# Reordering the weight product, its PSUM bank and the slot order in the first attention window

### Which function is being tuned?

```python
# attention: q, k, v are (4, 8, 576, 64)
scores = (1 / 8) * q @ k^T                                   # per batch and head, 576 x 576
scores = where(scores >= max(scores) - tau, scores, -1e9)    # tau = 0.02
attn   = exp(scores - max(scores))
attn   = attn / (sum(attn) + 1e-9)
x      = (attn @ v) as (2304, 512)                           # tokens x (heads * 64)

# first expert: w1, w2 (512 x 1024), w3 (1024 x 1024), w_out (1024 x 512)
u = ((x @ w1) * (x @ w2) @ w3) @ w_out                       # (2304, 512)

# second expert: w_in (512 x 2048), w_out2 (2048 x 512)
h = u @ w_in
out = (h * sigmoid(h)) @ w_out2                              # (2304, 512)
```

### What was edited?

In batch 0 the products w34 leave the list of jobs. Most are cut in two halves of 12 matmuls, and a half is issued at the end of a slot (none at the end of third slots from the second head on); the first and the last three stay whole. They use bank 1, together with the second pv of a head and one early w3t, and are read out in the slot after the one that ends them. All other jobs of the window use bank 0. TensorE gets its own function for the window: the third slot of a head runs pv, scores, pv, then the transpositions of the probabilities. x's four first low parts (batch 0, first half) are subtracted on VectorE, most of them a slot later, and no longer on GpSimd. The last quarter of w2 is loaded at slot 40.

```diff
--- before.py
+++ after.py
@@ -60,17 +60,18 @@
     FIRST = 3
     LAST = SLOTS + FIRST - 1
 
-    W34_FIRST = 2
-    W34_AT = {}
-    w34_todo = [("w3t", 0, 0), ("w3t", 0, 1)]
+    W3T_AT, W34_AT = {}, {}
     for n in range(KF):
-        for e in range(2):
-            w34_todo += [("w34", n, e)] + ([("w3t", n + 1, e)] if n < KF - 1 else [])
-    for s in range(W34_FIRST, SLOTS):
-        if w34_todo and (s == 2 or s % NT != 2 or w34_todo[0][0] == "w3t"):
-            W34_AT[s] = w34_todo.pop(0)
-    assert not w34_todo
+        W3T_AT[5 * n if n > 0 else 2], W3T_AT[5 * n + 3] = ("w3t", n, 0), ("w3t", n, 1)
+    for n in range(2 * KF):
+        job = ("w34", n // 2, n % 2)
+        at_slot = 5 * (n // 2) + (3 if n % 2 == 0 else 5)
+        if n in (0, 2 * KF - 3, 2 * KF - 2, 2 * KF - 1):
+            W34_AT[{0: 4, 2 * KF - 3: 35, 2 * KF - 2: 38, 2 * KF - 1: 39}[n]] = (job, 0, KF)
+        else:
+            W34_AT[at_slot], W34_AT[at_slot + 1] = (job, 0, KF // 2), (job, KF // 2, KF)
     W2_REST = max(W34_AT) + 1
+    assert NT == 5 and KF == 8 and W2_REST == SLOTS
     SCALE = 1.0 / 8.0
     assert D == 64 and SCALE * SCALE * D == 1.0 and 2 * D == P and REM * 2 == P and B == 4
 
@@ -258,8 +259,8 @@
             while todo and done + 1 <= room:
                 done += 2 if todo[0][0] == "u" else 1
                 plan[s].append(todo.pop(0))
-            if b == 0 and s in W34_AT:
-                plan[s].append(W34_AT[s])
+            if b == 0 and s in W3T_AT:
+                plan[s].append(W3T_AT[s])
             if t == 1 and len(plan[s]) > 2:
                 plan[s][1], plan[s][2] = plan[s][2], plan[s][1]
             if t == FULL and s > 0:
@@ -270,30 +271,40 @@
     ROOM = (1.0, 1.0, 0.0, 2.0, 2.0)
     LOOP = 1
     TAIL = B
-    plans = {0: plan_window(0), LOOP: plan_window(1), B - 1: plan_window(B - 1)}
-    order = {key: [job for s in plan for job in plan[s]] for key, plan in plans.items()}
-    order[TAIL] = dense_jobs()
-    per_window = len(order[LOOP])
-    assert per_window % 2 == 0
-    before = {0: 0, LOOP: len(order[0])}
-    before[B - 1] = before[LOOP] + (B - 2) * per_window
-    before[TAIL] = before[B - 1] + len(order[B - 1])
-    place_of = {key: {job: n for n, job in enumerate(jobs)} for key, jobs in order.items()}
+    plans = {b: plan_window(b) for b in range(B)}
+
+    def w34_ends(s):
+
+        return W34_AT.get(s, (None, 0, 0))[2] == KF
+
+    def bank_order():
+
+        order = []
+        for s, jobs in plans[0].items():
+            for n, job in enumerate(jobs):
+                order.append((job, n % 2 if s < 0 else int(job in (("pv", job[1], 1), ("w3t", 0, 1)))))
+            if w34_ends(s):
+                order.append((W34_AT[s][0], 1))
+        yield 0, order
+        for b in range(1, B):
+            yield b, [(job, n % 2) for n, job in enumerate(job for jobs in plans[b].values() for job in jobs)]
+        yield TAIL, [(job, n % 2) for n, job in enumerate(dense_jobs())]
+
+    turns, used = {}, [0, 0]
+    for b_of, jobs_of in bank_order():
+        for job_of, bank_of in jobs_of:
+            used[bank_of] += 1
+            turns[b_of, job_of] = (bank_of, used[bank_of])
 
     def fixed(b):
         return isinstance(b, int)
 
     def key_of(b):
-        return b if fixed(b) and (b in plans or b == TAIL) else LOOP
-
-    def turn(b, n):
-
-        key = key_of(b)
-        n += before[key]
-        return n % 2, n // 2 + 1 + ((b - LOOP) * (per_window // 2) if key == LOOP else 0)
+        return b
 
     def job_turn(b, job):
-        return turn(b, place_of[key_of(b)][job])
+
+        return turns[b, job]
 
     def wait_job(eng, b, job):
 
@@ -479,8 +490,8 @@
             if s == -FIRST:
                 sp_start(sp)
                 continue
-            if key_of(b) == 0 and W34_AT.get(s - 1, ("",))[0] == "w3t":
-                _, i, e = W34_AT[s - 1]
+            if b == 0 and s - 1 in W3T_AT:
+                _, i, e = W3T_AT[s - 1]
                 if e == 1 and i < KF - 1:
                     sp_load_w3(sp, i + 1)
             if key_of(b) == 0 and s + 3 in W_SLOTS and W_SLOTS.index(s + 3) % 2 == 0:
@@ -681,21 +692,50 @@
             for j in range(KF // 2):
                 col = (m * KF // 2 + j) * P
                 last = nc.tensor.transpose(acc[:, j * P:(j + 1) * P], w3_row[:, col:col + P], ident[:, :])
-        elif kind == "w34":
-
-            if i == 0 and m == 0:
+        last.then_inc(job_ready[bank], 1)
+
+    def pe_w34(pe, job, begin, end):
+
+        _, i, m = job
+        bank, n = job_turn(0, job)
+        acc = acc_ps[:, bank, :]
+        if begin == 0:
+            since(pe, bank_free[bank], n - 1)
+            if m == 0 and i == 0:
                 pe.wait_ge(wo_hi_made, 4)
                 pe.wait_ge(wo_lo_made, 8)
-            cols = slice(m * DM // 2, (m + 1) * DM // 2)
-            for kt in range(KF):
-                e, part = divmod(kt, W3T_PARTS)
-                if m == 0 and part == 0:
-                    wait_read(pe, 0, ("w3t", i, e))
-                hi, lo = w3t_hi[(2 * i + e) % 3], w3t_lo[(2 * i + e) % 3]
-                for n, (w, x) in enumerate(((hi, wo_hi), (hi, wo_lo), (lo, wo_hi))):
-                    last = nc.tensor.matmul(acc[:, 0:DM // 2], w[:, part, :], x[:, kt, cols],
-                                            start=(kt == 0 and n == 0), stop=(kt == KF - 1 and n == 2))
-        last.then_inc(job_ready[bank], 1)
+        cols = slice(m * DM // 2, (m + 1) * DM // 2)
+        for kt in range(begin, end):
+            e, part = divmod(kt, W3T_PARTS)
+            if m == 0 and part == 0:
+                wait_read(pe, 0, ("w3t", i, e))
+            hi, lo = w3t_hi[(2 * i + e) % 3], w3t_lo[(2 * i + e) % 3]
+            for n, (w, x) in enumerate(((hi, wo_hi), (hi, wo_lo), (lo, wo_hi))):
+                last = nc.tensor.matmul(acc[:, 0:DM // 2], w[:, part, :], x[:, kt, cols],
+                                        start=(kt == 0 and n == 0), stop=(kt == KF - 1 and n == 2))
+        if end == KF:
+            last.then_inc(job_ready[bank], 1)
+
+    def pe_first_window(pe):
+        for s, jobs in slots(0).items():
+            sums, others = split_jobs(jobs)
+            for job in sums[:1]:
+                pe_job(pe, 0, job)
+            if not sums and tile_there(0, s - 2):
+                pe_transpose(pe, 0, s - 2)
+            early = len(others) if s < 0 else 0 if s in W3T_AT and len(others) == 1 or sums else 1
+            for job in others[:early]:
+                pe_job(pe, 0, job)
+            if tile_there(0, s + 2):
+                pe_scores(pe, 0, s + 2)
+            for job in sums[1:]:
+                pe_job(pe, 0, job)
+            if sums and tile_there(0, s - 2):
+                pe_transpose(pe, 0, s - 2)
+            for job in others[early:]:
+                pe_job(pe, 0, job)
+            if s in W34_AT:
+                pe_w34(pe, *W34_AT[s])
 
     def pe_window(pe, b):
         for s, jobs in slots(b).items():
@@ -891,9 +931,11 @@
                 act_ab_hi(act, b - 1, *late)
                 late = None
             sums, others = split_jobs(jobs)
+            if b == 0 and w34_ends(s - 1):
+                act_job(act, 0, W34_AT[s - 1][0])
             if not sums and tile_there(b, s - 2):
                 act_pt_hi(act, b, s - 2)
-            exp_first = not jobs or jobs[0][0] in ("w34", "u")
+            exp_first = not jobs or jobs[0][0] in ("w3t", "u")
             if exp_first and tile_there(b, s + 1):
                 act_exp(act, b, s + 1)
             late = act_jobs(act, b, jobs[:1], late)
@@ -1133,12 +1175,17 @@
                 dve_threshold(dve, b, s + 1)
             if tile_there(b, s):
                 dve_inverse(dve, b, s)
+            if b == 0 and w34_ends(s - 1):
+                dve_job(dve, 0, W34_AT[s - 1][0])
             for job in sums:
                 dve_job(dve, b, job)
             if tile_there(b, s - 2):
                 dve_pt_lo(dve, b, s - 2)
             for job in others:
                 dve_job(dve, b, job)
+            for batch, pair, e in x_pieces(b, s - 1) + (x_pieces(b, s) if s == LAST else []):
+                if x_lo_on_dve((batch, pair, e)):
+                    dve_x_lo(dve, pair, e)
             if key_of(b) == 0 and s - 1 in WO_SLOTS:
                 n = WO_SLOTS.index(s - 1)
                 dve.wait_ge(wo_hi_made, n + 1)
@@ -1207,6 +1254,13 @@
         dve.wait_ge(out_tile, 12 * (c * PAIRS + PAIRS - 1) + TILE_DONE[tt])
         since(dve, o_stored, 16 * TT * c)
         nc.vector.tensor_copy(o_sb[tt][:, :], out_bank(tt)).then_inc(o_copied_dve, 1)
+
+    def dve_x_lo(dve, pair, e):
+
+        dve.wait_ge(x_hi_made[e], pair + 1)
+        cols = slice(e * HALF, (e + 1) * HALF)
+        nc.vector.tensor_tensor(x_lo[:, pair, cols], x_f[:, pair, cols], x_hi[:, pair, cols].bitcast(F32),
+                                ALU.subtract).then_inc(x_lo_made[e], 1)
 
```

(10 more changed lines are left out.)

### What does the profiler show before the change?

One profiled execution on the slowest core, in us unless ns is written; L12 is line 12 of the kernel. 1 busy time (PEld: TensorE's weight loads), 2 busy tenths in 40 slices (PEclk: granted clock), 3 DMA queues, 4 the chain that ended last, 5 costly groups with the idle time before them and its releaser, 6 DMA issues.

```text
span 1075.8 us, 20729 instructions
## 1 busy us (share of the span) xinstructions
PE 1036.8 (96%) x6960; PEld 980.8 (91%) x6960; DVE 700.1 (65%) x1622; ACT 598.4 (56%) x1213; POOL 574.0 (53%) x844
## 2 busy tenths in 40 slices
PE   5888889999999999999999999999999999999998
PEld 4878788999999999999999999999998999889997
DVE  6777777777767777777777542546658665775542
ACT  6566666766666666667666433343455445554432
POOL 6566667756657657657566421234445443444342
PEclk9999999999999999999999999999999999999999
DMA  6324231212212131211211021242213512231201
GB/s 185 96 75 127 80 76 40 50 50 49 47 52 57 30 80 29 62 47 37 61 43 45 23 80 37 75 149 79 66 52 100 175 46 72 79 126 51 80 20 58
DMA packets 112007, 74.97 MB, mean 70 GB/s; under 512 B 64544, under 2 KB 96288, under 8 KB 111904
## 3 DMA queue, kind: packets, MB, share of 16 engines
q1 hardware_dynamic: 111904, 73.66, 24.7%
HBM read 55.05 MB, written 9.44 MB: 60 GB/s over the span
## 4 chain that ended last, share of the span: by engine, by line
PE 86%; DVE 6%; issue 3%; ACT 3%; POOL 1%; DMA 0%; SPq 0%; DVEq 0%; ACTq 0%; POOLq 0%
PE acc_ps L664 19%; PE tr_ps L731 15%; PE sc_ps L758 11%; PE acc_ps L676 9%; PE acc_ps L646 6%; PE sc_ps L593 6%; PE acc_ps L758 5%; PE tr_ps L607 5%; PE acc_ps L696 4%; PE acc_ps L622 3%; DVE prob L1066 1%; DVE neg_max L1052 1%; DVE uo_lo L1189 1%; PE acc_ps L631 1%; PE acc_ps L648 1%
## 5 line engine op out<-in xcount | busy, mean ns | idle before, releaser
L1303 POOL TENSOR_SCALAR prob<-prob,row_inv,p_add 128x576 f32<-128x576 f32 (+1 forms) x160 | 133.4, 834 | 130.6 <-DVE row_inv L1081 130.6
L1362 POOL TENSOR_TENSOR g_lo<-gate,g_hi 128x384 fp32r<-128x384 f32 x96 | 103.3, 1086 | 106.1 <-ACT g_hi L964 106.1
L664 PE MATMUL acc_ps<-x_hi,w_hi 128*128 128x288 f32 x512 | 156.2, 305 | 3.2 <-POOL x_lo L1349 3.2
L664 PE MATMUL acc_ps<-x_lo,w_hi 128*128 128x288 f32 x512 | 150.9, 295 | 0.0
L664 PE MATMUL acc_ps<-x_hi,w_lo 128*128 128x288 f32 x512 | 150.9, 295 | 0.0
L1066 DVE SCALAR_TENSOR_TENSOR prob<-sc_ps,thresh,prob 128x576 f32<-128x576 f32 (+1 forms) x160 | 129.4, 808 | 19.8 <-ACT prob L806 19.7
L958 ACT ACTIVATE gate<-h_sb 128x384 f32<-128x384 f32 x96 | 50.5, 526 | 163.1 <-DVE h_sb L1203 163.1
L1052 DVE TENSOR_REDUCE neg_max<-sc_ps 128x1 f32<-128x576 f32 (+1 forms) x160 | 119.9, 749 | 21.8 <-PE sc_ps L593 21.8
L1203 DVE TENSOR_TENSOR h_sb<-tr_ps,part_sb 128x384 f32<-128x384 f32 x96 | 53.2, 554 | 120.9 <-PE tr_ps L731 120.8
L818 ACT CAST pt_hi<-tr_ps 128x512 fp32r<-128x512 f32 (+1 forms) x160 | 87.4, 546 | 69.4 <-PE tr_ps L607 68.4
L806 ACT ACTIVATE prob<-sc_ps,neg_max 128x576 f32<-128x576 f32 (+1 forms) x160 | 119.2, 745 | 12.1 <-DVE neg_max L1052 10.3
(11 more groups left out here) (130 smaller groups left out, 2866.3 us busy)
## 6 DMA issues: line engine op xcount, KB each, us to landing
w_f<-in_moe_w_in_dram SPq DMA_DIRECT2D x48, 256.0 KB, 4.4
wo_f<-in_moe_w_out_dram SPq DMA_DIRECT2D x24, 512.0 KB, 3.7
k_st<-k_st SPq DMA_DIRECT2D x62, 144.0 KB, 2.5
u_dram<-u_sb SPq DMA_DIRECT2D x32, 144.0 KB, 1.7
out_dram<-o_sb SPq DMA_DIRECT2D x18, 256.0 KB, 2.4
qk_nat<-in_q_dram SPq DMA_DIRECT2D x32, 128.0 KB, 2.1
qk_nat<-in_k_dram SPq DMA_DIRECT2D x32, 128.0 KB, 2.4
v_raw<-in_v_dram SPq DMA_DIRECT2D x32, 128.0 KB, 2.2
```

Source lines behind the costliest of these rows:

```text
L664: last = nc.tensor.matmul(acc[:, 0:HALF], w[:, kt, m * P:(m + 1) * P], x[:, kt, cols], start=(kt == 0 and w is hi and x is x_hi), stop=(kt ...
L1303: nc.gpsimd.tensor_scalar(p, p, row_inv[0:m, s % 2:s % 2 + 1], p_add[0:m, :], ALU.mult, ALU.add).then_inc(normed, 1)
L1362: nc.gpsimd.tensor_tensor(g_lo[g % 2][:, quarter, :], gate[:, quarter, :], g_hi[g % 2][:, quarter, :].bitcast(F32), ALU.subtract).then_inc ...
```

### How long did it take before?

| | us |
|---|---|
| time before, median of 3 runs | 1078.27 (1077.33 to 1078.38) |
| the profiled execution's own time | 1077.63 |
| its span in the trace | 1075.8 |
| TensorE busy | 1036.8 (96%) |
| VectorE busy | 700.1 (65%) |
| ScalarE busy | 598.4 (56%) |
| GpSimd busy | 574.0 (53%) |

### Faster or slower?

Run time went up by 0.6%.

The changed kernel takes 1085.3 us (median; 1081.44 to 1086.55) against 1077.86 us before (1076.6 to 1078.38): a ratio over all runs of 1.006, 95% interval 1.0048 to 1.0073. It is 0.6% slower (the medians are 7.4 us apart), where 1069 us was forecast.

A forecast was written before the change was run, and what follows sets the result against it. The prediction took TensorE as the unsaturated pace setter of batch 0. From 1078.3 us it subtracted 10.4 (bank waits), 0.8 (x's last low) and 1 (smoother slots) and added 3 back: about 1069 us, range 1062 to 1077.

The forecast's parts named there:

- TensorE sets the pace and has 17.93 us of idleness to give.: Batch 0, 30 to 180 us: TensorE paces but is busy 132.07 of 150 us, leaving 17.93 us idle.
- Most of the 10.4 us of bank waits go.: Batch 0: most of four TensorE waits for the two shared accumulator banks, 10.4 us together, vanish; the sum subtracts 10.4 us.
- the 0.8 us of the sum: Batch 0: the 1.5 us wait for x's last low part on GpSimd shrinks to perhaps 0.7 us.
- I take back about 3 us.: Batch 0 window: remainder transpositions following w3 transpositions in bank 0, and late VectorE read-outs, return about 3 us.
- the 1 us for smoother slots: Batch 0: smoother slots may remove 1 us of the 7 us of TensorE idleness that isn't a bank wait.
- The strongest way to the other side: Batch 0: VectorE/ScalarE softmax chain sets slot length, bank 0 serialises; idleness only moves, about 1081 us; slower by over 0.2%: 0.09.

### Why was the prediction wrong?

**The main cause.** In batch 0 the change left TensorE without work while the other engines ran a chain of 2.5 us (read out the second product of probabilities and values, cast the high part of the transposed probabilities, subtract their low part, mask the next tile), so it stood still for 1.87 us (once 2.02 us) ahead of the fourth slot's scores in each of seven heads. That took back what the freed banks had given. Behind five of these seven pauses the granted clock then fell to 1.2 GHz for about 3.5 us, and that made the kernel slower: with two matmuls that nobody needs (0.24 us) put into each pause and all else as changed, the kernel took 1077.31 us instead of 1085.3 us, and its pauses of 1.63 us were followed by no dip. The two traces show it head by head, from the end of one pause to the end of the next: 65.59 to 85.52 us is 19.93 us with a dip, and 65.63 to 84.12 us is 18.49 us without. The five stretches with a dip are 1.31 to 1.60 us longer than the same stretches without, 7.25 us in sum, the whole difference of the two spans (1081.4 and 1074.2 us).

**"TensorE sets the pace and has 17.93 us of idleness to give."** Right as a reading, wrong as a stock to draw on. The prediction took waits off this idleness as if nothing else would fill their place. Over the first 210 us TensorE stood still for 31.16 us before and 30.86 us after. The idleness moved and stayed.

**"Most of the 10.4 us of bank waits go."** Right, all went. Where the clock holds, a head is shorter: 18.50 us after, from the end of its pause at 47.09 us to that at 65.59 us, against 19.21 us before (from one remainder transposition at 107.42 us to the next at 126.63 us). With the clock held by two needless matmuls a head, the kernel was 3.2 us ahead of the one before at the sixth head's remainder tile (its transposition starts at 130.62 against 133.80 us) and only 0.7 us ahead two heads later (169.04 against 169.71 us): most of the gain was lost again in the last two heads, where the changed kernel has the last two transpositions of w3 one and two slots later than before. No run takes that part apart. With the third slot's old order put back and the rest of the change kept, the kernel took 1075.72 us, 0.21% below the kernel before: that is what banks, halves, the late read-out and x's low parts together are worth here, pauses included. The wait for x's last low part shrank from 1.54 to 1.14 us, 0.4 us and not the 0.8 us of the sum; that part was not run alone.

**"I take back about 3 us."** This is the step that failed first. The 3 us stood for remainder transpositions that follow w3 transpositions in bank 0 and for late read-outs by VectorE. What came back was another wait: that for the masked tile grew from 3.2 to 14.6 us, with 2.0 us more under the name of a transfer at the same place, so 13.4 us, not 3. I had read the whole product at the head of the fourth slot only as the cause of bank waits, and not asked what else it did. It covered the chain: in the kernel before it kept TensorE at work from 121.14 to 124.01 us while the mask ended at 123.3 us. Moving just that product behind the scores in the kernel before, with the order of its banks untouched, brought a pause of 1.67 to 1.84 us into each of seven heads and gave 1088.62 us against 1077.84 us.

**No term for the clock.** This is the second step that failed: the sum took TensorE's speed as given, for which it had no more reason than that the clock read 1.00 over this stretch before the change. The clock's share is 7.6 to 8 us, measured by filling the pauses with 12 and with 2 needless matmuls a head (1077.66 and 1077.31 us against 1085.3 us). With the measured sizes in place, and the 1 us for smoother slots left out, the prediction's own sum would read 1078.3 - 10.4 - 0.4 + 13.4 + 7.6 = 1088.5 us against the 1085.3 us measured. The waits are not simply additive: with the clock held, pauses and all, the kernel came out at 1077.31 us, level with before, so the pauses took back the gain and the clock made the loss. The Trainium skill ("TensorE: Matmul & The Clock Gate", Part 1: The HAM clock gate) says that the array is throttled by default, that activity releases the throttle, and that the two states to be seen are 1.2 and 2.4 GHz. The traces agree on the two states: cut into slices of 1 or 2 us, the dips read 0.50, with other values only where a slice cuts an edge.

**"The strongest way to the other side: the softmax chain sets the length of a slot, late read-outs lengthen it, bank 0 serialises its users; 1081 us."** Half of it came; a slower kernel had been given a chance of 0.09. The idleness did only move, and the chain of the other engines did hold TensorE up, but in one slot of five and because its cover was gone: with 12 needless matmuls in the pause a head took the same 18.50 us. Bank 0 did not serialise in the change as made: its new waits behind the start-up came to 2.5 us, none longer than 0.6 us. It can: with half a product moved from the end of the fourth slot to the end of the third, the pauses went in six heads, but the remainder transposition waited 1.11 us in each of them for the read-out of the w3 transposition before it, and the time was 1078.01 us, equal to before. The 1081 us named there had no clock in it either.

**The part of the third slot's order.** The change moved the transpositions of the probabilities from the head of a head's third slot to its end and one product of probabilities and values behind the scores. Undoing this alone took the changed kernel from 1085.3 to 1075.72 us. The pauses stayed (1.67 us in most heads), so the order does not make them. Apart from the clock it costs 1 to 3 us (with the pauses filled by 12 matmuls in both, 0.9967 against 0.9991 of before; with pauses left and no dips in both, 0.9979 against 0.9989), and the rest of the difference, some 7 to 8 us, is the dips, of which the trace with the old order has none in this stretch. The prediction had no term for the order.

**What stays open.** What decides whether the clock falls. Seven pauses of 1.63 us (with two needless matmuls) and the eleven of 1.67 to 1.69 us (five with the old order, six with the product moved in the kernel before) were followed by none; of pauses of 1.86 and 1.87 us in the changed kernel five of six were, and so was one of 1.84 us with the product moved in the kernel before; the one of 2.02 us was not, nor were one of 1.85 and one of 1.97 us with the old order, nor the one of 1.87 us left where half a product filled the other heads. So length alone doesn't tell; what else does, no run here took apart, and each kernel has one trace. Nor was the full design tried in which every slot, the third too, gets its share of the product while the remainder transposition keeps its distance from the w3 transposition.

### What carries over to other kernels?

Before filler work is moved, ask of its old place two things: which wait it causes, and which chain of the other engines it covers; the second is invisible in a list of waits, because a covered chain waits for nothing. A repeated pause on TensorE can have a price beyond its length: look at the granted clock behind it, and if it dips, a few needless matmuls in the pause tell the clock's share from the wait's in one run. When idle time before and after agree and the kernel is slower, compare matmuls per busy microsecond.

### What did the runs show of the hardware that I had not expected?

Pauses under 2 us were enough for the clock to fall: behind 1.87 us of standing still it was at 0.50 for most of 3.5 us, at 1.31 to 1.60 us of lost time a dip, on top of the pause itself. And it was a matter of 0.24 us: two matmuls of 0.12 us each, which shortened the pauses to 1.63 us, left none of the five dips. All seven executions of the changed kernel had a mean clock of 0.986 to 0.992, and the twenty of the kernels with 2 and with 12 needless matmuls 0.994 to 1.0, so this was no accident of one trace.
